# VectorE takes the eighth output sum of a chunk ahead of the low part of product 3's operand

## The edit

In `dve_chunk` the call that makes the low part of operand 3 of the next chunk moves from ahead of `dve_y(d, g, 7)` to behind it. At the two borders where a weight's low part stands ahead of the eighth sum, operand 3's low part now comes behind that too.

```diff
             dve_y(d, g, 6)
-            if more:
-                dve_operand_lo(d, g + 1, 3)
             if c == NC - 1 and ps + 1 < PASSES:
                 for i, k in LO_BEHIND.get(ps + 1, []):
                     if i == 0:
                         dve_unit_lo(d, ps + 1, i, k)
             dve_y(d, g, 7)
+            if more:
+                dve_operand_lo(d, g + 1, 3)
             if c == NC - 1 and ps + 1 < PASSES:
                 for i, k in LO_BEHIND.get(ps + 1, []):
                     if i > 0:
```

## The program it belongs to

```
x = attention(q, k, v)                 # (4 x 576 tokens, 512), two branches summed
g = x @ w_gate; val = x @ w_val        # 512 -> 1536
y = (g * sigmoid(g) * val) @ w_out     # 1536 -> 512
h = max(y @ w_in, 0)                   # 512 -> 2048
out = (h * h) @ w2_out                 # 2048 -> 512
```

## The kernel as it stood

| | |
|---|---|
| time, median of 3 runs | 902.51 us (902.2 to 905.28) |
| profiled execution, time | 902.55 us |
| its span | 900.8 us |
| TensorE busy | 886.6 us (98%) |
| VectorE busy | 650.7 us (72%) |
| ScalarE busy | 400.4 us (44%) |
| GpSimd busy | 219.7 us (24%) |
| low parts of operands, VectorE line 1758, 96 of one form | 92.0 us, 982 ns each |
| granted TensorE clock | 1.0 |

### One profiled run, no edit

One profiled execution on the slowest core, in us unless ns is written; L12 is line 12 of the kernel. 1 busy time (PEld: TensorE's weight loads), 2 busy tenths in 40 slices (PEclk: granted clock), 3 DMA queues, 4 the chain that ended last, 5 costly groups with the idle time before them and its releaser, 6 DMA issues.

```text
span 900.8 us, 17396 instructions
## 1 busy us (share of the span) xinstructions
PE 886.6 (98%) x6794; PEld 865.1 (96%) x6794; DVE 650.7 (72%) x1113; ACT 400.4 (44%) x733; POOL 219.7 (24%) x278
## 2 busy tenths in 40 slices
PE   7899999999999999999999999999999999999998
PEld 5699999999999999999999999999999999999998
DVE  7986676652878485887575898585788575788784
ACT  3575555652464344645343544242535242435331
POOL 5776456543431001502001321000412000202000
PEclk9999999999999999999999999999999999999999
DMA  7873443212312021311312220010232020221422
GB/s 217 235 221 92 123 123 102 69 59 84 108 45 71 1 71 48 106 60 36 106 36 95 94 95 1 1 36 24 83 106 71 1 71 1 82 83 50 127 71 71
DMA packets 70881, 71.38 MB, mean 79 GB/s; under 512 B 27280, under 2 KB 58000, under 8 KB 70800
## 3 DMA queue, kind: packets, MB, share of 16 engines
q1 hardware_dynamic: 68496, 65.55, 24.2%
q10 hardware_dynamic: 2304, 4.72, 1.4%
HBM read 56.10 MB, written 14.16 MB: 78 GB/s over the span
## 4 chain that ended last, share of the span: by engine, by line
PE 85%; DVE 7%; POOL 2%; issue 2%; ACT 2%; DMA 1%; SPq 1%; DVEq 0%; POOLq 0%; ACTq 0%
PE mlp_ps L1050 12%; PE mlp_ps L1052 12%; PE mlp_ps L1051 12%; PE scores L1050 8%; PE scores L1052 8%; PE scores L1051 8%; PE xp L1050 4%; PE xp L1052 4%; PE xp L1051 4%; PE tr L1052 2%; PE tr L1050 2%; PE tr L1051 2%; DVE ring L1758 1%; DVE ring_raw L1752 1%; PE xp L938 1%
## 5 line engine op out<-in xcount | busy, mean ns | idle before, releaser
L1484 ACT ACTIVATE wh_hi<-hbuf 128x384 fp32r<-128x384 f32 x144 | 70.8, 522 | 93.2 <-DVE hbuf L1795 67.6
L722 POOL TENSOR_TENSOR w_raw<-w_raw 128x256 f32<-128x256 f32 x16 | 13.8, 861 | 360.8 <-DMA w_raw<-w_in 360.8
L1803 DVE TENSOR_TENSOR wh_lo<-hbuf,wh_hi 128x384 fp32r<-128x384 f32 x144 | 76.5, 561 | 24.2 <-ACT wh_hi L1484 20.9
L1758 DVE TENSOR_TENSOR ring<-ring_raw,ring 128x768 fp32r<-128x768 f32 x96 | 92.0, 982 | 0.0
L1433 ACT ACTIVATE ring<-ring_raw 128x768 fp32r<-128x768 f32 x96 | 75.3, 836 | 28.9 <-DVE ring_raw L1752 28.6
L1050 PE MATMUL scores<-ring,w_hi 128*128 128x384 f32 x240 | 80.3, 334 | 0.2 <-ACT hbuf L1458 0.2
L1052 PE MATMUL mlp_ps<-ring,w_lo 128*128 128x384 f32 x240 | 80.2, 334 | 0.0
L1051 PE MATMUL scores<-ring,w_hi 128*128 128x384 f32 x240 | 80.2, 334 | 0.0
L1052 PE MATMUL scores<-ring,w_lo 128*128 128x384 f32 x240 | 80.2, 334 | 0.0
L1050 PE MATMUL mlp_ps<-ring,w_hi 128*128 128x384 f32 x240 | 80.2, 334 | 0.0
L1051 PE MATMUL mlp_ps<-ring,w_hi 128*128 128x384 f32 x240 | 80.2, 334 | 0.0
(11 more groups left out here) (211 smaller groups left out, 2527.7 us busy)
## 6 DMA issues: line engine op xcount, KB each, us to landing
ring_raw<-x_whole SPq DMA_DIRECT2D x24, 384.0 KB, 3.7
ring_raw<-y_whole SPq DMA_DIRECT2D x24, 384.0 KB, 3.6
qk_sb<-qT SPq DMA_DIRECT2D x16, 288.0 KB, 3.6
qk_sb<-kT SPq DMA_DIRECT2D x16, 288.0 KB, 4.8
v_grp<-v SPq DMA_DIRECT2D x32, 144.0 KB
x_whole<-x_f ACTq DMA_DIRECT2D x16, 288.0 KB, 2.4
y_whole<-ypart SPq DMA_DIRECT2D x3, 1536.0 KB, 5.7
v_win<-v SPq DMA_DIRECT2D x64, 64.0 KB, 2.8
```

Source lines behind the costliest of these rows:

```text
L722: nc.gpsimd.tensor_tensor(block(5), block(7), block(4), ALU.add).then_inc(s_usum[i], 1)
L1484: nc.scalar.activation(hi[:, f, t, :], hbuf[:, e, :], ACT.Copy).then_inc(s_shhi, 1)
L1758: nc.vector.tensor_tensor(ring[:, SLOTS[g][p], 1, :, :], whole(g, p), ring[:, SLOTS[g][p], 0, :, :].bitcast(F32), ALU.subtract).then_inc(s ...
L1803: nc.vector.tensor_tensor(lo[:, f, t, :], hbuf[:, e, :], hi[:, f, t, :].bitcast(F32), ALU.subtract)\
```

## On the chip

Run time stayed within half a per cent, down by 0.18%.

| | before | after |
|---|---|---|
| time, median | 902.79 us (20 runs, 902.07 to 905.28) | 901.32 us (20 runs, 899.96 to 903.15) |
| ratio, 95% interval | | 0.9982 [0.9975, 0.9989] |
| profiled span | 900.8 us | 900.5 us |
| TensorE busy | 886.6 us (98%) | 888.2 us (99%) |
| first matmul of the 15 chunks to the last, by their starts | 246.16 to 897.17: 651.01 us | 247.08 to 896.97: 649.89 us |

The gain is 1.47 us by the medians; the interval of the ratio is 1.0 to 2.3 us. The two profiled spans alone (0.3 us apart) would hide it. The execution profiled after the change took 902.37 us, 1.05 us over its median: the part ahead of the 15 chunks (attention and the first pass), which the change doesn't touch, ended 0.92 us later in it, and the 15 chunks took 1.12 us less than before.

A forecast was written before the change was run, and what follows sets the result against it. TensorE was taken to bound the stretch. From 902.51 us, gaps worth 0.88 and 0.68 us, less some 0.2 us coming back, left a gain of about 1.3 us: 901.2 us, range 900.0 to 902.9.

The forecast's parts named there:

- That the sum and not the low part is on TensorE's path: At chunk borders: the eighth sum frees product 4's bank; the low part's reader comes ten products later; two waits, 1.2 us.
- That twelve borders give nothing: In most chunks the eighth sum was in time; the later low part moves the next combination up to 0.95 us, covered.
- That the two gaps are worth 0.88 and 0.68 us, and go wholly: TensorE's gaps at 525.26 and 387.65 us: the eighth sum starts about 0.87 us earlier, gaining 0.88 and 0.68 us.
- That some 0.2 us of the gain go back into a wait for a weight's low part: Product 2 of the second group needs a weight's low part, begun at 526.18 and unmoved; some 0.2 us may come back.
- The sum: Over the whole kernel: the two gaps less what comes back leave a gain of about 1.3 us, predicted time 901.2 us.
- The slower side that the prediction named: VectorE's later work, up to 0.95 us in about ten chunks, met by TensorE: about 912 us; slower by over 0.5%: 0.02.

## Looking back

### Why the prediction was right, and where its terms were off

The main cause: behind the last chunk of pass 1 and of pass 2, VectorE finished the eighth output sum after TensorE had wanted its PSUM bank for product 4, since a low part that only the tenth product needs stood ahead of it. With the two swapped at these two borders alone the kernel took 901.37 us; with the swap at the twelve others, 902.64 us; the whole change took 901.32 us, the kernel before 902.79 to 902.95 us. With the sum put off behind the next chunk's first combination at every border, the kernel took 915.34 us, and TensorE waited at all 14.

**That the sum and not the low part is on TensorE's path: right.** The prediction took the wait that the profile put down to the sum (1.2 us in two waits) and the order of the code. With the swap neither wait is listed, and the two gaps of 1.70 us in all shrank to one of 0.13 us. The Trainium skill ("Perfetto Trace Analysis", Optimization Strategy) reads a profile in the same way: find the gaps of the engine whose time is to be cut, and the instruction whose semaphore ends each. The trace agrees: all gaps that the change touched fell from 1.70 us to 0.55 us, 1.15 us less, and the 15 chunks got 1.12 us shorter.

**That twelve borders give nothing: right in outcome, and safer than forecast.** Before the change the eighth sum was over 0.75 to 2.37 us ahead of product 4 at all twelve. The low part, now later, met nobody: with the twelve swaps alone the ratio to the kernel before was 0.9999 [0.9988, 1.0011]. The prediction had let the low part push the next combination back by up to 0.95 us. At ten of the twelve borders it did not move at all (2.80 us after the chunk's first matmul in both traces, as it waits for ScalarE there); at the two behind passes 3 and 4 it moved by 0.65 us (2.89 to 3.54 us), and no gap of TensorE followed.

**That the two gaps are worth 0.88 and 0.68 us, and go wholly: 1.56 us forecast, 1.57 us measured, by two errors that cancelled.** The prediction counted from the last start ahead of the gap to the first behind it. The matmul behind that one starts 0.25 us later and not 0.17 us, so the gaps cost 0.95 and 0.75 us, 0.14 us more in all. But one did not go wholly. The sum at the second border came 0.82 us earlier, counted from the chunk's first matmul, and not 0.87 us. Product 4 started 0.15 us after it ended, as before, which left 0.13 us of the wait.

**That some 0.2 us of the gain go back into a wait for a weight's low part: right in kind, too small.** The prediction named the wait at the second border, where product 2 of the second group meets a weight's low part; it cost 0.32 us. It had not named the 0.10 us that the same product lost at the first border. Together 0.42 us came back. With operand 3's low part behind the weight's low parts at the two borders (one run), these waits went, and the next, 0.31 us ahead of product 3, showed; by code and time it is for a combination that VectorE makes. So VectorE's chain there is late in several links, and the swap mends the first.

**The sum.** About 1.3 us were forecast (901.2 us). The chunks got 1.12 us shorter in the traces, and the medians 1.47 us apart (interval 1.0 to 2.3 us). In the gaps 1.57 us were gained and 0.42 us given back, 1.15 us net: the return is the term that was too small. That the time itself came out within 0.12 us of the forecast is in part luck. The forecast started from 902.51 us, the median of three runs; in 20 runs the kernel before has 902.79 us. The slower side that the prediction named, VectorE's later work met by TensorE in every chunk (912 us), did not come about.

**Why these two borders, and not others: read from the trace, not tried.** At the first of the two the eighth sum ended 3.66 us after the chunk's first matmul (383.85 to 387.51 us), at an ordinary one 2.25 us (292.33 to 294.58 us). In the last chunks of passes 1 and 2 VectorE also makes low parts of the next pass's weights, but that was caught up: it then sat idle for 1.75 us, and went on at 366.89 us, 16.96 us ahead of the next chunk's first matmul, exactly as at the ordinary border (275.37 us). At the second of the two it is the same (2.25 us idle, then 505.00 us, 16.96 us ahead). The delay comes later, while VectorE makes the operands of the next chunk and GpSimd sums weight blocks. The two low parts after the third output sum, at the first border, GpSimd beside them, and the same two low parts at the ordinary border, all before the change:

```profile
378.39 2.45 DVE L1758 TENSOR_TENSOR ring<-ring_raw,ring 128x768 fp32r<-128x768 f32 x2
...
377.15 1.45 POOL L725 TENSOR_TENSOR w_raw<-w_raw 128x256 f32<-128x256 f32 x1
378.57 1.45 POOL L727 TENSOR_TENSOR w_raw<-w_raw 128x256 f32<-128x256 f32 x1
...
286.08 1.82 DVE L1758 TENSOR_TENSOR ring<-ring_raw,ring 128x768 fp32r<-128x768 f32 x2
```

They took 2.45 us against 1.82 us, and the two operand sums ahead of them 2.56 us against 1.82 us: together 1.37 us of the 1.41 us by which the eighth sum came later. In the 15 chunks 92 low parts that met no GpSimd instruction took 0.94 to 0.97 us each, and the six that met one 1.03 us or 1.49 to 1.50 us. Two of these six are in the last chunk of pass 3, behind which the eighth sum was 2.15 us early all the same. No run moved GpSimd's work, so this stays a reading of the trace.

### What to carry to other kernels

When an engine behind the bottleneck does a list of small jobs at a border, order them by when their readers come, and count a job that only frees a PSUM bank as one with a reader. The Trainium skill ("PSUM — Partial Sum Buffer", PSUM bank collisions raise a hardware error) asks for semaphores that guard PSUM by bank and quadrant, or simply by bank. The kernel does so: product 4 writes the bank that the sum reads, and waits for it. The trace shows the wait (product 4 resumed at 525.95 us, 0.14 us after the sum ended); no run here leaves the guard out. Look for the borders where TensorE shows the gap: two of 14 held the whole gain here. And compare the stretch in which a small change acts, from its first to its last matmul, as the spans of two single executions can differ by as much elsewhere (0.92 us here).

### What the runs showed that was not expected

- A wait costs more than its idle time in the profile. The row behind a gap says 0.71 us idle where the starts give 0.95 us. In the kernel with the late sum, 14 waits of 10.3 us cost, with 0.24 us more for each, 13.7 us. Less the 1.7 us of gaps that the kernel before had, that is 12.0 us, and the chunks got 12.08 us longer (651.01 to 663.09 us). Of the 0.24 us, 0.16 us is that matmuls overlap (a record of 0.33 us, a step of 0.17 us), and 0.08 us is the slower second start.
- The releaser named for the weight load is to be taken with care. Before the change the profile put 1.8 us of it down to a low part (line 1758). In the kernel with the late sum, where the sum held product 4 at all 14 borders, it put 14.3 us down to no releaser at all ("issue"). The row of the matmul itself named the sum in both.
